# A fused attention and two-layer kernel: the last head alternates scores and values by key tile, and the first weights of both MLP layers are split behind the attention

## The chip, the cores and the metric

The kernel runs on one core of a Trainium2 chip. The metric is the device time of one execution in microseconds (us), lower is better.

## What is computed

All arrays are fp32; batch 2, sequence 768, 8 heads of 64 features, so 16 heads in all and a model width of 512.

```
# attention, per head; q_bucket, k_bucket: 6 sign bits of q @ proj and k @ proj
scores = where(q_bucket == k_bucket, q @ k.T / sqrt(64), -1e9)
attn = exp(scores - max); attn /= sum(attn) + 1e-9
x = attn @ v                                   # heads side by side: (2, 768, 512)
# mixer with a Fourier transform and an MLP
u = x + real(fft(fft(x, axis=1), axis=2))
x = u + relu(layernorm(u) @ w_ch1) @ w_ch2     # w_ch1 512x2048, w_ch2 2048x512
# gated layer
h = gelu(x @ w_in); u, v = halves of h
x = x + (u * (w_sg @ (layernorm(v) * g_ln) + b_sg)) @ w_out
```

Matrices are multiplied in two rounded parts: an upper part (the fp32r copy that ScalarE makes, names with H) and a lower part (source minus upper, names with L, made by VectorE or GpSimd). A product is three matmuls: upper by upper, upper by lower, lower by upper.

## The kernel before

**Engines and order.** Each engine has its own instruction stream, written out by hand, and semaphores join them. The attention is a pipeline over heads: `times` runs `one_time(it, u)` for each head (the middle ones in a hardware loop, the last four, heads 13 to 16 of the counter, written out), and in each time an engine works at several heads at once (`t.has(n)`, `t.head(n)`: the head n ahead). The last two heads (14 and 15) are `late`: their values are computed in another shape (L969 to L972: for each key tile and each of six query tiles one matmul with the exponentials as weights and the values with a column of ones as 65 columns, so that the sums come with them), and GpSimd sums no exponentials for them.

**A head on TensorE.** `scores(t, 0, kt)` (L943) makes for key tile kt two halves of 384 queries in two banks, two matmuls each. Each half waits until ScalarE's `exponentials` (L1417) has read the bank's last scores. `values(t, 0, part)` (L955) multiplies the exponentials of key tiles 2 part and 2 part + 1 with the values; it waits for the exponentials of both and raises `pv_step` at its end, on which ScalarE waits before it writes the exponentials of even tiles (there are four slots). In the last head's time (15) the order on TensorE is: scores 0, scores 1, values of head 14 part 2, scores 2, values part 0, scores 3, scores 4, values part 1, scores 5; the last part of the values stands in time 16.

**First weights.** W1 (w_ch1) and W2 (w_ch2) are loaded in pairs by SP (`load_w1`, `load_w2`) into two slots each. For pair 0 ScalarE makes the upper parts in time 14: `weights_hi(0)` (three copies, 1024 elements per partition in all) behind exponentials 4, and `w2_upper(0)` (1024 elements) behind exponentials 5. GpSimd makes the lower parts in the same time: `first_weights_lower` (L650, three subtractions) and `w2_lower(0)` (L656), behind `weight_sums(1)` and ahead of `finish_head` of head 13 and of the transfers of the Fourier tables T1L, T2H and T2L in time 15. SP's `load_w1(2)` waits for `w1_lo` 3, the end of these three; `load_w2(1)`, `load_w1(3)` and `load_w2(2)` stand behind it in the same queue.

**Behind the attention.** VectorE folds the tokens and features of each batch's halves (passes n = 0 to 3, `fold_tokens`, `fold_features`, `fold_mirrored`), ScalarE rounds the result (`fold_hi(n)`: yHL and the small z0H), VectorE subtracts (`fold_lo(n)`: yHL and z0L, L1908 and L1910). TensorE's first transform (`transform_group`, groups 0 to 3 for batch 0, 4 to 7 for batch 1) waits for both; its results are rounded by ScalarE (`transformed_hi`, GH) and VectorE (`transformed_lo`, GL), mirrored (MH, ML) and transformed again (`second_transform`). VectorE adds the residual, takes the statistics, GpSimd the reciprocal deviation (`reciprocal_deviation`, L761), VectorE normalises (`normalise`, L2053), TensorE transposes, and ScalarE and VectorE round again for the pairs of the MLP (`plain_product`, `product`, `second`). ScalarE's loop over the batches (L1615 to L1632) does for batch 0: four `transformed_hi`, `mirrored`, `fold_hi(2)`, `fold_hi(3)`.

Of the kernel before, what the change touches and what calls it, by code (L numbers as in the profile page):

```python
# [10 lines left out]
HEADS = B * H  # L11
# [5 lines left out]
T = S // P  # L17
# [44 lines left out]
def mixer_kernel(nc, q, k, v, proj, w_ch1, w_ch2, w_in, g_ln, w_sg, b_sg, w_out,  # L62
                 t1_hi, t1_lo, t2_hi, t2_lo, out):
    with ExitStack() as ctx:
# [184 lines left out]
        EXP_FREE = 2  # L249
# [12 lines left out]
        def late(t, ahead):  # L262

            return not t.looped and t.head(ahead) >= HEADS - 2

        def out_bank(t, ahead):
            return SUM_BANK if late(t, ahead) and t.head(ahead) == HEADS - 1 else PV_BANK
# [326 lines left out]
        def _(pool):  # L594
# [55 lines left out]
            def first_weights_lower():  # L650
                for i, rows in enumerate(w1_parts(0)):
                    pool.wait_ge(w1_hi, i + 1)
                    pool.tensor_tensor(M1["W1L"][:, 0, rows, :, :], w1_source(0, i), rd(M1["W1H"][:, 0, rows, :, :]),
                                       ALU.subtract).then_inc(w1_lo, 1)
# [74 lines left out]
            def one_time(it, u):  # L729
                t = Time(it, u)  # L730
                if not t.looped and t.head(0) == HEADS - 2:
                    load_first_table(A["T1H"], t1_hi)
                if not t.looped and t.head(0) == HEADS - 1:
                    pool.wait_ge(rows_in, 32 * (HEADS - 1))
                    load_first_table(A["T1L"], t1_lo)
                    load_second_tables()
                if t.has(0) and not late(t, 0):
                    sum_exponentials(t, 0, 0)
                if t.has(-1):
                    fill_head(t, -1)  # L740
                if t.has(1):
                    split_lower(t, 1)
                if t.has(0) and not late(t, 0):
                    sum_exponentials(t, 0, 1)
                    sum_exponentials(t, 0, 2)
                    sum_exponentials(t, 0, 3)
                if t.has(1):
                    matches(t, 1)
                if t.has(0) and not late(t, 0):
                    sum_exponentials(t, 0, 4)  # L750
                if not t.looped and t.head(0) == HEADS - 2:
                    weight_sums(1)
                    first_weights_lower()
                    w2_lower(0)
                if t.has(-1):
                    finish_head(t, -1)

# [22 lines left out]
                    pool.tensor_tensor(M2["WinL"][:, c // 2, cols], R2["WinR"][:, c // 2, cols],  # L780
                                       rd(M2["WinH"][:, c // 2, cols]), ALU.subtract).then_inc(win_lo, 1)

            for block in range(2):
                reciprocal_deviation(0, block)
            for n in range(NP):
                if n and n + 1 < NP and not plain(n + 1):
                    weight_sums(n + 1)
# [56 lines left out]
        def _(pe):  # L844
# [107 lines left out]
                    mm(dst, A["kP"][0:KFULL, s, tile(kt)], A["qP"][0:KFULL, s, half(a)], True, False)  # L952
                    mm(dst, A["kX"][:, s, tile(kt)], A["qX"][:, s, half(a)], False, True).then_inc(st_rdy, 1)

            def values(t, ahead, part):  # L955
                g, s, bank = t.head(ahead), t.slot(ahead), out_bank(t, ahead)
                if part == 0:
                    pe.wait_ge(v_in[s], 32 * t.turn(ahead) + 32)
                    if bank == PV_BANK:
                        pe.wait_ge(mean_done, g + MEAN_FREE)  # L960
                    else:
                        pe.wait_ge(pv_out, g - 1 + OUT_FREE)
                    pe.wait_ge(vsum_step, g + 1)
                    if is_first(t, ahead):
                        pe.wait_ge(max_done, T + 5)
                    mm(PS[:, bank, MEAN_AT:MEAN_AT + D], ones[:, :], A["vsum"][:, s, :], True, True)
                pe.wait_ge(exp_done, 2 * T * g + 4 * part + 4 + EXP_FREE)
                for kt in (2 * part, 2 * part + 1):
                    if late(t, ahead):  # L969
                        for j in range(T):  # L970
                            last = mm(PS[:, bank, j * (D + 1):(j + 1) * (D + 1)], A["E"][:, e_slot(t, ahead, kt), tile(j)],
                                      A["vn"][:, s, kt, :], False, kt == T - 1, skip_group_check=True)  # L972
                    else:
                        for a in range(2):
                            last = mm(PS[a * D:(a + 1) * D, bank, 0:HALF], A["vn"][:, s, kt, 0:D],
                                      A["E"][:, e_slot(t, ahead, kt), half(a)], kt == 0, kt == T - 1)
                last.then_inc(pv_step, 1)

            def denominators(t, ahead):
                g = t.head(ahead)  # L980
# [100 lines left out]

            def one_time(it, u):
                t = Time(it, u)
                if t.has(0):
                    scores(t, 0, 0)
                if t.has(2):
                    hash_bits(t, 2, 1)
                if t.has(1):
                    scores_for_max(t, 1, 3)
                if t.has(0):  # L1090
                    scores(t, 0, 1)
                if t.has(-1):
                    values(t, -1, 2)
                if t.has(1):
                    scores_for_max(t, 1, 4)
                if t.has(0):
                    scores(t, 0, 2)
                if t.has(3):
                    transposes(t, 3)
                if t.has(1):  # L1100
                    scores_for_max(t, 1, 5)
                if t.has(0):
                    values(t, 0, 0)
                    scores(t, 0, 3)
                if t.has(2):
                    scores_for_max(t, 2, 0)
                if t.has(-1) and not late(t, -1):
                    denominators(t, -1)
                if t.has(0):
                    scores(t, 0, 4)  # L1110
                if t.has(3):
                    hash_bits(t, 3, 0)
                if t.has(1):
                    max_rows(t, 1)
                if t.has(2):
                    scores_for_max(t, 2, 1)
                if t.has(0):
                    values(t, 0, 1)
                    scores(t, 0, 5)
                if t.has(2):  # L1120
                    scores_for_max(t, 2, 2)
                if t.has(-1) and not late(t, -1):
                    turn_back(t, -1)
# [279 lines left out]
        def _(act):  # L1403
# [127 lines left out]
            def one_time(it, u):  # L1531
                t = Time(it, u)
                if t.has(0):
                    exponentials(t, 0)
                if t.has(2):
                    low_rows(t, 2, 1)
                if t.has(0):
                    exponentials(t, 1)
                if not t.looped and t.head(0) == HEADS - 1:
                    fold_hi(0)  # L1540
                if t.has(2):
                    mask_rows(t, 2, 0)
                if t.has(-1) and not late(t, -1):
                    raw_output(t, -1)
                if t.has(2):
                    mask_rows(t, 2, 1)
                if t.has(3):
                    upper_keys(t, 3)
                if t.has(0):
                    exponentials(t, 2)  # L1550
                if t.has(3):
                    upper_queries(t, 3)
                if t.has(1):
                    split_upper(t, 1)
                if t.has(0):
                    exponentials(t, 3)
                if t.has(-1) and not late(t, -1):
                    raw_sums(t, -1)
                if t.has(0):
                    exponentials(t, 4)  # L1560
                if t.has(1):
                    rows_of_maximum(t, 1)
                if not t.looped and t.head(0) == HEADS - 2:
                    weights_hi(0)
                if t.has(3):
                    low_rows(t, 3, 0)
                if t.has(0):
                    exponentials(t, 5)
                if not t.looped and t.head(0) == HEADS - 2:
                    w2_upper(0)  # L1570
                if not t.looped and t.head(0) == HEADS:
                    fold_hi(1)

# [41 lines left out]
            for b in range(B):  # L1615
                for p in range(2):
                    for pair in range(2):
                        transformed_hi(b, p, pair)
                        if b and 2 * p + pair < 3:
                            weights_hi(1, (2 * p + pair,))  # L1620
                mirrored(b)
                if b + 1 == B:
                    for n in range(T):
                        un_copy(n, 4 + n % 4)
                        if n == TH - 1:
                            un_hi(0, 0)
                            un_hi(0, 1)
                    un_hi(0, 2)
                    un_hi(0, 3)
                if b + 1 < B:  # L1630
                    fold_hi(2 * b + 2)
                    fold_hi(2 * b + 3)  # L1632

            def x_hi(b, j):
                act.wait_ge(xt_rdy, b * T + j + 1)
# [689 lines left out]
```

## Time and profile before

| | us |
|---|---|
| three runs | 722.94, 723.13, 726.05 |
| median | 723.13 |
| the profiled execution | 722.94 |
| its span, first to last instruction | 721.1 |

| engine | busy us | share of the span |
|---|---|---|
| TensorE (matmul) | 708.7 | 98% |
| VectorE | 477.6 | 66% |
| ScalarE | 381.2 | 53% |
| GpSimd | 353.0 | 49% |

The page divides the span by engine and by stage. A row of the timeline has the start in us, the busy time in us, the engine, the line, the operation, out<-in, the shapes and how many operations are merged; in brackets stands the idle time ahead of it and what ended it. Almost all matmuls are recorded at L846, the helper `mm`. The attention takes the first 258 us, the Fourier stage follows to about 298, then the MLP's pairs and the gated layer.

### The profile page before, as it was taken

The numbers are of one execution on the slowest core, as the hardware profiler recorded it, in microseconds if no ns is written. First come the engines' busy times: TensorE is split into PE (matmuls) and PEld (weight loads), VectorE is DVE, ScalarE is ACT, GpSimd is POOL, SyncE is SP. The second block draws the span as 40 slices with busy tenths as digits, with TensorE's granted clock in tenths as the row PEclk, the third lists the DMA queues.
The fourth block names the chain that finished last, engine by engine and source line by source line (L and its number), as shares of the span: only waits on it lengthen the run. The fifth ranks groups of instructions, "written<-read, shape, count | busy, mean of one in ns | idle before, by whom it ended". The sixth has DMA issues, their size and how long they took to land.

```text
span 721.1 us, 11703 instructions
## 1 busy us (share of the span) xinstructions
PE 708.7 (98%) x3865; PEld 584.0 (81%) x3865; DVE 477.6 (66%) x698; ACT 381.2 (53%) x707; POOL 353.0 (49%) x351
## 2 busy tenths in 40 slices
PE   8999999999999999999999999999999999999998
PEld 7766667666666899988888888999998888888886
DVE  8878787878786799976555677544434775347533
ACT  5778887888784634554444445444542554025300
POOL 4678788878887910224633152536633355005400
PEclk9999999999999999999999999999999999999999
DMA  5233232323233230131111122722003000010001
GB/s 120 56 77 80 57 77 62 82 55 77 61 91 126 67 120 1 31 87 58 60 60 59 58 59 71 255 84 60 30 2 145 1 1 0 30 59 0 1 15 73
DMA packets 71076, 45.18 MB, mean 63 GB/s; under 512 B 44997, under 2 KB 61561, under 8 KB 70521
## 3 DMA queue, kind: packets, MB, share of 16 engines
q1 hardware_dynamic: 69656, 40.99, 20.8%
q0 software_dynamic: 576, 3.43, 1.4%
q8 instruction: 26, 0.43, 0.3%
q10 hardware_dynamic: 800, 0.20, 0.1%
q14 instruction: 18, 0.14, 0.1%
HBM read 35.42 MB, written 3.15 MB: 53 GB/s over the span
## 4 chain that ended last, share of the span: by engine, by line
PE 89%; DVE 6%; ACT 2%; POOL 1%; issue 1%; DMA 1%; SPq 0%; ACTq 0%; DVEq 0%; POOLq 0%
PE PS L846 84%; DVE un L2053 2%; DVE mneg L1817 1%; PE PS L875 1%; PE PS L1135 1%; PE PS L1306 1%; PE PS L1352 1%; PE PS L1297 1%; ACT E L1425 1%; PE PS L992 1%; DVE st L2041 0%; DVE W1L L2086 0%; DMA qk<-in_q_dram 0%; DVE ops L1809 0%; DVE hL L2102 0%
## 5 line engine op out<-in xcount | busy, mean ns | idle before, releaser
L846 PE MATMUL PS<-ops 98*128 98x384 f32 (+1 forms) x576 | 133.6, 358 | 2.6 <-ACT E L1425 1.1
L846 PEld LDWEIGHTS PS<-ops 98*128 98x128 f32 (+1 forms) x576 | 95.6, 189 | 42.7 <-ACT E L1425 20.0
L1817 DVE TENSOR_REDUCE mneg<-PS 128x1 f32<-128x768 f32 x96 | 91.4, 956 | 37.3 <-PE PS L846 36.5
L1425 ACT ACTIVATE E<-PS 128x384 f32<-128x384 f32 x192 | 83.4, 486 | 42.4 <-PE PS L846 41.7
L674 POOL TENSOR_TENSOR esum<-esum,E 128x768 f32<-128x768 f32 x56 | 102.7, 1833 | 2.8 <-ACT E L1425 0.3
L659 POOL TENSOR_TENSOR W2L<-W2R,W2H 128x1024 fp32r<-128x1024 f32 x16 | 38.9, 2428 | 112.2 <-ACT W2H L1405 112.2
L2102 DVE SCALAR_TENSOR_TENSOR hL<-pre,hH 128x384 fp32r<-128x384 f32 x42 | 43.8, 1042 | 51.1 <-ACT hH L1669 51.1
L846 PE MATMUL PS<-BH,W1H 128*128 128x384 f32 x228 | 76.8, 337 | 0.3 <-DVE hL L2102 0.2
L846 PE MATMUL PS<-BH,W1L 128*128 128x384 f32 x228 | 76.9, 337 | 0.0
L846 PE MATMUL PS<-BL,W1H 128*128 128x384 f32 x228 | 76.1, 334 | 0.0
L846 PE MATMUL PS<-W2H,hH 128*128 128x512 f32 x192 | 75.4, 393 | 0.0
L846 PE MATMUL PS<-W2H,hL 128*128 128x512 f32 x192 | 74.9, 390 | 0.0
L846 PE MATMUL PS<-W2L,hH 128*128 128x512 f32 x192 | 74.8, 390 | 0.0
L846 PE MATMUL PS<-E,vn 128*64 128x384 f32 x336 | 63.5, 499 | 0.0
L1669 ACT ACTIVATE hH<-pre 128x384 fp32r<-128x384 f32 x42 | 22.1, 526 | 58.7 <-PE PS L846 52.2
L846 PEld LDWEIGHTS PS<-BH,W1H 128*128 128x128 f32 x228 | 42.8, 188 | 3.5 <-DVE hL L2102 1.0
L846 PEld LDWEIGHTS PS<-BL,W1H 128*128 128x128 f32 x228 | 42.8, 188 | 2.3
L846 PEld LDWEIGHTS PS<-BH,W1L 128*128 128x128 f32 x228 | 42.8, 188 | 0.0
L846 PEld LDWEIGHTS PS<-W2H,hL 128*128 128x128 f32 x192 | 36.0, 188 | 7.7
L1405 ACT ACTIVATE part<-PS 128x384 f32<-128x384 f32 x56 | 27.3, 488 | 25.3 <-PE PS L846 25.3
L846 PEld LDWEIGHTS PS<-W2L,hH 128*128 128x128 f32 x192 | 36.0, 188 | 5.3
L846 PEld LDWEIGHTS PS<-W2H,hH 128*128 128x128 f32 x192 | 36.0, 188 | 5.2
(217 smaller groups left out, 1583.9 us busy)
## 6 DMA issues: line engine op xcount, KB each, us to landing
W1R<-in_moe_w_ch_dram SPq DMA_DIRECT2D x32, 256.0 KB, 3.1
W2R<-in_moe_w_ch_dram SPq DMA_DIRECT2D x32, 256.0 KB, 2.9
ops<-ops SPq DMA_DIRECT2D x30, 192.0 KB, 2.8
qk<-in_k_dram SPq DMA_DIRECT2D x32, 96.0 KB, 2.4
vn<-in_v_dram SPq DMA_DIRECT2D x32, 96.0 KB, 2.5
out_dram<-X SPq DMA_DIRECT2D x12, 256.0 KB, 2.0
qk<-in_q_dram SPq DMA_DIRECT2D x30, 96.0 KB, 2.5
WsgR<-in_moe_w_sg_dram SPq DMA_DIRECT2D x1, 2304.0 KB, 8.5
```

Source lines behind the costliest of these rows:

```text
L659: pool.tensor_tensor(M1["W2L"][:, s, :, :], M1["W2R"][:, s, :, :], rd(M1["W2H"][:, s, :, :]), ALU.subtract).then_inc(w2_lo, 1)
L674: pool.tensor_tensor(dst[:, :], first, A["E"][:, e_slot(t, ahead, kt), :], ALU.add).then_inc(esum_step, 1)
L846: return pe.matmul(dst, lhs, rhs, start=start, stop=stop, **kw)
L875: last = pe.transpose(PS[:, PREP_BANK + a, tile(c)], A["qk"][:, t.slot(ahead, 2), a * TH + c, :], ident[:, :])
L992: last = pe.transpose(PS[:, SUM_BANK, tile(c)], A["outT"][:, tile(c)], ident[:, :])
L1135: last = pe.transpose(PS[:, bank, tile(kt)], M1["un"][:, N % T, tile(kt)], ident[:, :])
L1405: return act.activation(dst, src, ACT.Copy, scale=scale)
L1425: act.activation(A["E"][:, e_slot(t, 0, kt), half(a)], PS[:, ST_BANK + a, 0:HALF], ACT.Exp, scale=EXP_SCALE).then_inc(exp_done, 1)
L1669: act.activation(M1["hH"][:, quarter, :], src, ACT.Relu).then_inc(hhi_done, 1)
L1817: dve.tensor_reduce(A["mneg"][:, s, j:j + 1], PS[:, bank:bank + 2, 0:HALF], AX.XY, ALU.max, negate=True).then_inc(max_done, 1)
L2053: dve.tensor_scalar(M1["un"][:, c, :], X[:, N, :], M1["mv"][:, c, 0:1], M1["rstd"][:, c:c + 1], ALU.subtract, ALU.mult).then_inc(un_done, 1)
L2102: dve.scalar_tensor_tensor(M1["hL"][:, quarter, :], src, 0.0, rd(M1["hH"][:, quarter, :]), ALU.max, ALU.subtract).then_inc(hlo_done, 1)
```

## The change

TensorE gets an order of its own for the last head (`last_head`), in which values go by single key tiles; `values` takes the tiles to work at, waits for the exponentials of the last of them, and raises `pv_step` only behind the second of a part. Time 16 has no values left on TensorE. ScalarE's `weights_hi(0)` and `w2_upper(0)` move from time 14 to behind `fold_hi(3)`. GpSimd's `first_weights_lower` moves from time 14 to behind the attention, ahead of the first reciprocal deviation, and `w2_lower(0)` to between the first and the second.

```diff
@@ -263,6 +263,9 @@
 
             return not t.looped and t.head(ahead) >= HEADS - 2
 
+        def is_last(t):
+            return not t.looped and t.head(0) == HEADS - 1
+
         def out_bank(t, ahead):
             return SUM_BANK if late(t, ahead) and t.head(ahead) == HEADS - 1 else PV_BANK
 
@@ -750,8 +753,6 @@
                     sum_exponentials(t, 0, 4)
                 if not t.looped and t.head(0) == HEADS - 2:
                     weight_sums(1)
-                    first_weights_lower()
-                    w2_lower(0)
                 if t.has(-1):
                     finish_head(t, -1)
 
@@ -780,8 +781,10 @@
                     pool.tensor_tensor(M2["WinL"][:, c // 2, cols], R2["WinR"][:, c // 2, cols],
                                        rd(M2["WinH"][:, c // 2, cols]), ALU.subtract).then_inc(win_lo, 1)
 
-            for block in range(2):
-                reciprocal_deviation(0, block)
+            first_weights_lower()
+            reciprocal_deviation(0, 0)
+            w2_lower(0)
+            reciprocal_deviation(0, 1)
             for n in range(NP):
                 if n and n + 1 < NP and not plain(n + 1):
                     weight_sums(n + 1)
@@ -952,9 +955,9 @@
                     mm(dst, A["kP"][0:KFULL, s, tile(kt)], A["qP"][0:KFULL, s, half(a)], True, False)
                     mm(dst, A["kX"][:, s, tile(kt)], A["qX"][:, s, half(a)], False, True).then_inc(st_rdy, 1)
 
-            def values(t, ahead, part):
+            def values(t, ahead, part, tiles=(0, 1)):
                 g, s, bank = t.head(ahead), t.slot(ahead), out_bank(t, ahead)
-                if part == 0:
+                if part == 0 and tiles[0] == 0:
                     pe.wait_ge(v_in[s], 32 * t.turn(ahead) + 32)
                     if bank == PV_BANK:
                         pe.wait_ge(mean_done, g + MEAN_FREE)
@@ -964,8 +967,8 @@
                     if is_first(t, ahead):
                         pe.wait_ge(max_done, T + 5)
                     mm(PS[:, bank, MEAN_AT:MEAN_AT + D], ones[:, :], A["vsum"][:, s, :], True, True)
-                pe.wait_ge(exp_done, 2 * T * g + 4 * part + 4 + EXP_FREE)
-                for kt in (2 * part, 2 * part + 1):
+                pe.wait_ge(exp_done, 2 * T * g + 4 * part + 2 * tiles[-1] + 2 + EXP_FREE)
+                for kt in (2 * part + n for n in tiles):
                     if late(t, ahead):
                         for j in range(T):
                             last = mm(PS[:, bank, j * (D + 1):(j + 1) * (D + 1)], A["E"][:, e_slot(t, ahead, kt), tile(j)],
@@ -974,7 +977,22 @@
                         for a in range(2):
                             last = mm(PS[a * D:(a + 1) * D, bank, 0:HALF], A["vn"][:, s, kt, 0:D],
                                       A["E"][:, e_slot(t, ahead, kt), half(a)], kt == 0, kt == T - 1)
-                last.then_inc(pv_step, 1)
+                if tiles[-1]:
+                    last.then_inc(pv_step, 1)
+
+            def last_head(t):
+                scores(t, 0, 0)
+                scores(t, 0, 1)
+                values(t, -1, 2)
+                scores(t, 0, 2)
+                values(t, 0, 0, (0,))
+                scores(t, 0, 3)
+                values(t, 0, 0, (1,))
+                scores(t, 0, 4)
+                values(t, 0, 1, (0,))
+                scores(t, 0, 5)
+                values(t, 0, 1, (1,))
+                values(t, 0, 2)
 
             def denominators(t, ahead):
                 g = t.head(ahead)
@@ -1081,6 +1099,9 @@
 
             def one_time(it, u):
                 t = Time(it, u)
+                if is_last(t):
+                    last_head(t)
+                    return
                 if t.has(0):
                     scores(t, 0, 0)
                 if t.has(2):
@@ -1089,7 +1110,7 @@
                     scores_for_max(t, 1, 3)
                 if t.has(0):
                     scores(t, 0, 1)
-                if t.has(-1):
+                if t.has(0):
                     values(t, -1, 2)
                 if t.has(1):
                     scores_for_max(t, 1, 4)
@@ -1560,14 +1581,10 @@
                     exponentials(t, 4)
                 if t.has(1):
                     rows_of_maximum(t, 1)
-                if not t.looped and t.head(0) == HEADS - 2:
-                    weights_hi(0)
                 if t.has(3):
                     low_rows(t, 3, 0)
                 if t.has(0):
                     exponentials(t, 5)
-                if not t.looped and t.head(0) == HEADS - 2:
-                    w2_upper(0)
                 if not t.looped and t.head(0) == HEADS:
                     fold_hi(1)
 
@@ -1630,6 +1647,8 @@
                 if b + 1 < B:
                     fold_hi(2 * b + 2)
                     fold_hi(2 * b + 3)
+                    weights_hi(0)
+                    w2_upper(0)
 
             def x_hi(b, j):
                 act.wait_ge(xt_rdy, b * T + j + 1)
```

## Rows read from the trace of the kernel before

**Rows 1.** The page, busy time, share of the span and instructions by engine.

```profile
PE 708.7 (98%) x3865; PEld 584.0 (81%) x3865; DVE 477.6 (66%) x698; ACT 381.2 (53%) x707; POOL 353.0 (49%) x351
```

**Rows 2.** Chain of waits, 238 to 262: start, length, what.

```profile
241.04 0.95 ACT W2H L1405
...
250.09 0.50 ACT E L1425
```

**Rows 3.** Timeline of TensorE, last head.

```profile
240.81 0.94 PE L846 MATMUL PS<-ops 98*128 98x384 f32 x4
242.42 1.00 PE L846 MATMUL PS<-ops 98*128 98x384 f32 x4 [0.67 <-ACT E L1425]
...
249.46 0.94 PE L846 MATMUL PS<-ops 98*128 98x384 f32 x4
250.63 1.01 PE L846 MATMUL PS<-ops 98*128 98x384 f32 x4 [0.23 <-ACT E L1425]
251.48 2.79 PE L846 MATMUL PS<-vn,E 128*128 128x65 f32 x24
254.07 0.94 PE L846 MATMUL PS<-ops 98*128 98x384 f32 x4
255.63 2.89 PE L846 MATMUL PS<-vn,E 128*128 128x65 f32 x24 [0.61 <-ACT E L1425]
258.33 0.34 PE L846 MATMUL PS<-T1H,yHL 128*128 128x194 f32 x1
```

**Rows 4.** Timeline of ScalarE: the first weights, and the place behind fold_hi(3).

```profile
237.58 1.23 ACT L1405 ACTIVATE W1H<-W1R 128x512 fp32r<-128x512 f32 x3
...
240.93 1.06 ACT L1405 ACTIVATE W2H<-W2R 128x1024 fp32r<-128x1024 f32 x1
...
276.18 0.19 ACT L1405 ACTIVATE z0H<-fold 128x3 fp32r<-128x3 f32 x1
279.44 0.60 ACT L1405 ACTIVATE GH<-PS 128x2 fp32r<-128x2 f32 x2 [3.07 <-PE PS L846]
```

**Rows 5.** GpSimd's subtractions of W1: durations ns min/median/max, first and last start.

```profile
L653 POOL TENSOR_TENSOR W1L<-W1R,W1H x3: 732/1283/2250, 240.4 to 242.3; 128x256 fp32r<-128x256 f32 x2, 128x512 fp32r<-128x512 f32 x1
```

**Rows 6.** Timeline of GpSimd, 222 to 306.

```profile
238.19 1.43 POOL L646 TENSOR_TENSOR W1S<-W1S,W1R 128x256 f32<-128x256 f32 x1
...
249.47 0.86 POOL L623 TENSOR_TENSOR fill<-nomatch,vmean 128x384 f32<-128x384 f32 x1
```

**Rows 7.** Timeline of VectorE, 222 to 306.

```profile
237.56 1.47 DVE L1990 TENSOR_TENSOR Y<-Z 128x762 f32<-128x762 f32 x1
...
249.38 0.98 DVE L1910 TENSOR_TENSOR z0L<-Z,z0H 128x3 fp32r<-128x3 f32 x1
250.50 2.67 DVE L1981 TENSOR_TENSOR Z<-fold 128x768 f32<-128x768 f32 x2
...
273.72 0.94 DVE L1990 TENSOR_TENSOR Y<-fold 128x762 f32<-128x762 f32 x1
...
275.26 1.75 DVE L1908 TENSOR_TENSOR yHL<-Y,yHL 128x1536 fp32r<-128x1536 f32 x1
276.92 0.15 DVE L1910 TENSOR_TENSOR z0L<-Z,z0H 128x3 fp32r<-128x3 f32 x1
...
287.71 0.56 DVE L2000 TENSOR_TENSOR GL<-PS,GH 128x384 fp32r<-128x384 f32 x1 [0.83 <-ACT GH L1405]
```

**Rows 8.** Timeline of TensorE, the second batch's transform.

```profile
277.18 0.33 PE L846 MATMUL PS<-T1H,yHL 128*128 128x194 f32 x1
```

**Rows 9.** VectorE's normalisations: durations ns min/median/max, first and last start.

```profile
L2053 DVE TENSOR_SCALAR un<-X,mv,rstd x12: 536/1440/2681, 285.4 to 415.8; 128x512 f32<-128x512 f32 x12
```

**Rows 10.** Chain of waits, 220 to 310.

```profile
289.21 1.31 PE PS L1135 x12
```

**Rows 11.** Timelines of the DMA queue of SP and of GpSimd, 222 to 306.

```profile
260.60 0.93 SPq L479 DMA_DIRECT2D W1R<-in_moe_w_ch_dram  x2
...
303.57 0.74 POOL L643 TENSOR_TENSOR W1S<-W1R 128x256 f32<-128x256 f32 x1 [11.29 <-DVE W1L L2086]
```

## Prediction

> All times are of the profiled execution, in us from the start of its span unless marked ns.
>
> **What bounds the kernel now.** First the busy times of the page: TensorE is busy for 98% of the span, at a full granted clock, with VectorE at 66% and ScalarE at 53% [rows 1]. So a change is worth what it takes from TensorE's few idle places, less what it puts there. Next the chain of waits over the end of the attention. The reader is to look for pieces that aren't TensorE's: the split of W2's upper half on ScalarE stands on it with 0.95, and so do exponentials [rows 2]. Then TensorE's own timeline [rows 3]: the four score matmuls of a key tile and the value matmuls of two key tiles (24 instructions) alternate, and the places where a start is later than the work ahead of it explains are the idle ones. There are three in the last head: scores of tile 1 (idle 0.67), of tile 4 (0.23) and the last values (0.61), each released by ScalarE's exponentials. Behind 258.33 the Fourier stages run nearly without a gap up to 277.18.
>
> **Change 1, the last head's order.** Before, scores of tile 3 start at 249.46 and those of tile 4 at 250.63; a group of scores with what follows takes 0.85 (250.63 to 251.48) or about 0.80, so tile 4 starts 0.37 late. Scores of tile 5 start at 254.07 and the last values at 255.63, 0.76 late [rows 3]. Scores of a tile to the start of its first exponential take 0.63 (249.46 to 250.09), and two exponentials then hold the values until 1.56 behind the start of the scores (254.07 to 255.63) [rows 2, 3]. After the change one tile of values, half of 254.07 - 251.48 = 2.59, so 1.30, lies between any two groups of scores from tile 2 on. 0.80 + 1.30 = 2.10 is more than 1.56, so neither scores nor values wait any more. No instruction is added: the same 72 value instructions and 24 score matmuls run. What could cost is one more switch from scores to values (tile 3). No row shows a score group without a switch behind it in this head; between 0 and the 0.17 of one score matmul (a group of four in 0.80 less three more of them leaves little else) I take 0, as 0.80 and 0.85 already are groups with a switch. ScalarE's exponential of tile 4 waits for both value tiles 0 and 1; the second of these now stands ahead of the scores of tile 4, so it is no new wait. Gain: 0.37 + 0.76 = 1.13 (low 0.9, high 1.2).
>
> **Change 2a, the splits leave ScalarE and GpSimd in head 14.** The W2 copy stands in the chain from 241.04 to 241.99 and held the first exponential of the last head [rows 2]. Without it that exponential starts 0.63 behind the scores at 240.81, so at 241.44, ends 0.50 later, and scores of tile 1 start at 241.98 instead of 242.42 [rows 2, 3]. Gain 0.44 (0.3 to 0.5). The W1 copies (1.23 for three) lay in ScalarE's idle time [rows 4] and give nothing there. On GpSimd the sums and table transfers behind the removed subtractions come earlier; nobody waits for them late, so 0 on the path. GpSimd's fill and addition for head 14 come earlier too and no longer hold VectorE's z0L (0.98 instead of 0.15) and the sum behind it (2.67 for two that take 0.95 each) [rows 7]; how they block each other is told below. With the 0.44 that makes about 2 for VectorE against 1.57 for TensorE, so VectorE keeps up, and the whole gain of 1.57 reaches the Fourier stages.
>
> **Change 2b, where the splits go.** ScalarE: the three copies (1.23) and the W2 copy (1.06) follow fold_hi(3), whose last copy, of z0H, ends at 276.37, and the next work is released at 279.44 after 3.07 idle [rows 4]. 2.3 fits: 0 on ScalarE, and 1.5 at most if that cover were gone.
>
> GpSimd: three subtractions of W1 (512, 256 and 256 elements) and one of W2 (1024). The shortest and the middle of the three W1 rows are 732 and 1283 ns; the 2250 ns one waited [rows 5]. GpSimd was idle here, but VectorE is not, and the two block each other when VectorE reads two tensors of SBUF. The rows: the same VectorE subtraction takes 0.94 beside an idle GpSimd (273.72) and 1.47 at 237.56 beside a busy one; GpSimd's subtraction there (238.19), of 256 elements like the one of 732 ns [rows 5], takes 1.43. And the tiny z0L subtraction at 249.38, 0.15 elsewhere, took 0.98: GpSimd's fill was issued at 249.47, just as the VectorE operation ahead of z0L ended, got in between, and z0L ended with it [rows 6, 7]. So they take turns by whole instructions, and GpSimd gets in at the handover.
>
> This bears on one place of the critical path. TensorE starts the second batch's transform at 277.18 [rows 8] when VectorE's fold_lo(2) (275.26 to 277.01) and its z0L (276.92 to 277.07) are done [rows 7]. ScalarE's first W1 copy would start some 0.09 ahead of 276.37 (as its operations overlap in the rows), last 0.61 (half of the 1024 elements that take 1.23), and end at 276.89. GpSimd starts 0.04 to 0.08 later (TensorE starts 0.04 behind the exponential that ends at 250.59), so by 276.97, 0.04 ahead of the end of fold_lo(2). It then has the turn at 277.01, for 1.28 less 0.14 of overlap: until 278.15. z0L ends at 278.17 and TensorE starts at 278.28: 1.10 lost. ScalarE's copies and VectorE's fold_lo(2) both start behind the same VectorE operation (the one behind 273.72), so the shift by 1.57 doesn't move them against each other.
>
> By the Trainium skill, the page "Advanced Engine Details and Errata", section Mode Summary, GpSimd and VectorE instructions in a two-port mode block each other; the subtractions here are fp32 with two inputs and in no such mode, and by that rule alone z0L would not wait and the sum would be -1.57. The page "GPSIMD Engine Reference", section Key points, adds VectorE instructions with two SBUF inputs, and by that it is -0.47.
>
> What is late next: fold_lo(3) and its z0L wait for the other two subtractions in turn, some 1.6 for VectorE, so they end about 2.8 behind the new start of the transform; it needs them 45 matmuls behind its start, over 4 at 0.1 each. Then W2's subtraction (2.4) follows the first reciprocal deviation on GpSimd, just as VectorE's three normalisations are due (285.4). Those take 536 ns at least and 2681 at most [rows 9], the long ones while that subtraction runs. VectorE would end them about 290.3 instead of 286.9 (three of 0.54, less overlap), and GL of the last group follows at 290.9 instead of 288.3. VectorE had idled 0.83 ahead of it, and the transposes stand at 289.21 on TensorE, 1.1 later now [rows 10]. By my sum VectorE is 2.5 late where TensorE can bear about 2.6 (the mirrored halves), and 1.3 late at the first hidden quarters, where it can bear 1.3. So 0 is added, with thin margins; 0 to 1.5 as bounds (1.5: the subtraction's 2.4 less the idle 0.83).
>
> SP: load_w1(2) waits for GpSimd's first three subtractions, so it moves from 260.60 to about 280, with three more transfers queued behind it. Its first reader, GpSimd's sums at 303.57, waited for VectorE then [rows 11]; 20 us remain: 0.
>
> **Sum.** -0.44 - 1.13 + 1.10 + 0 = -0.47. The profiled execution took 722.94 with a span of 721.1, and the median of three is 723.13, 0.19 above it. So 722.47 for such an execution, 722.66 as a median: 722.7.
>
> **Rivals.**
> 1. z0L wins the handover. Then TensorE starts on time, GpSimd's first subtraction falls on the residual (which reads PSUM), and fold_lo(3) is late by 1.1 to 1.3 with room. VectorE is late behind W2's subtraction by about 1.9, of which TensorE feels 0.4. -1.57 + 0.4 = -1.17: 722.0. For it: the thin margin of 0.04. Against: the row at 249.38.
> 2. No blocking that matters: -1.57, so 721.6. Against: the rows of 1.47 and 0.98.
> 3. Slower: the moved W2 subtraction makes VectorE the bound of the second transform. Mechanism: normalisations blocked for 2.4, then the last GL, the mirrored copies and the first lower halves late in a row. Price up to 1.5 on top of -0.47: +1.0, 724.1. It decides from 0.47 of stall between 288 and 306. For it: margins of 0.1 in my sum. Against: VectorE idled 0.83 and more there.
> 4. The alternation doesn't fill what it should, because each switch between a 98-row and a 128-row operand costs: 1.13 shrinks to about 0.5, and the time is 723.3.
>
> **How the numbers follow.** Forecast 0.45; rival 1 0.2; rival 2 0.1; rival 3 0.17; rival 4 0.08. The range 721.3 to 724.3 takes in all these cases; what is left out is a stall I don't see. A difference of 0.5%, 3.6 us, is about what a measurement of this kernel can tell from no change, and no case reaches it: same 0.95; faster 0.02; slower 0.03, for a deeper pile-up behind VectorE.
>
> **What would show it.** In the changed trace: no idle time released by exponentials on TensorE from tile 2 of the last head on, and the first transform about 1.6 earlier (256.8); z0L of the third pass at about 1.2 instead of 0.15 and TensorE idle about 1.3 ahead of its second transform; the three normalisations starting with one of some 2.3; no wait of TensorE for them or for the mirrored copies. The prediction is wrong if the transform starts less than 1.3 earlier, if z0L keeps 0.15, or if TensorE waits over 0.3 in all between 280 and 306.

## The result, and the profile after

| | median us | runs |
|---|---|---|
| before | 723.12 | 20 |
| after | 721.75 (721.51 to 722.21) | 20 |

The ratio is 0.9981 with a 95% interval of 0.9975 to 0.9987: 1.4 us gained, less than the 0.5% that was called a difference, and clear of zero. The forecast was 722.7 in a range of 721.3 to 724.3. In each comparison one to four of the 20 to 29 runs of the kernel before took about 726, at a granted clock of 0.995 instead of 0.999 to 1.0; ratios and their intervals count them, medians hardly do, so differences of medians are read first in what follows. TensorE's busy time is the same and the span is 0.9 shorter. The profile's page after:

```profile
PE 708.6 (98%) x3865; PEld 584.6 (81%) x3865; DVE 478.8 (66%) x698; ACT 381.6 (53%) x707; POOL 355.7 (49%) x351
```

The helper `mm` is now line 849, ScalarE's exponentials 1446, its copies 1426, z0L 1929, the normalisation 2072. TensorE's timeline of the last head, which answers to [rows 3]:

```profile
241.12 0.93 PE L849 MATMUL PS<-ops 98*128 98x384 f32 x4
242.29 1.00 PE L849 MATMUL PS<-ops 98*128 98x384 f32 x4 [0.23 <-ACT E L1446]
243.13 2.79 PE L849 MATMUL PS<-vn,E 128*128 128x65 f32 x24
...
247.99 0.94 PE L849 MATMUL PS<-ops 98*128 98x384 f32 x4
248.77 1.45 PE L849 MATMUL PS<-vn,E 128*128 128x65 f32 x12
250.03 0.96 PE L849 MATMUL PS<-ops 98*128 98x384 f32 x4
250.82 1.45 PE L849 MATMUL PS<-vn,E 128*128 128x65 f32 x12
252.08 0.95 PE L849 MATMUL PS<-ops 98*128 98x384 f32 x4
252.86 4.13 PE L849 MATMUL PS<-vn,E 128*128 128x65 f32 x36
256.80 0.34 PE L849 MATMUL PS<-T1H,yHL 128*128 128x194 f32 x1
```

Value groups of one key tile (12 instructions) lie between the scores, and no bracket stands behind the scores of tile 1: no more waits for exponentials. This execution reached the last head 0.31 later than the one before (241.12 against 240.81), so stretches are compared, not clock times. From the first scores of the last head to the first transform it is 15.68 instead of 17.52.

What was given back shows behind the second batch's transform of the same kernel, in the groups in order of time. On ScalarE:

```profile
274.66 1.23 ACT L1426 ACTIVATE W1H<-W1R 128x512 fp32r<-128x512 f32 x3
275.80 1.04 ACT L1426 ACTIVATE W2H<-W2R 128x1024 fp32r<-128x1024 f32 x1
277.83 0.60 ACT L1426 ACTIVATE GH<-PS 128x2 fp32r<-128x2 f32 x2 [0.99 <-PE PS L849]
```

On GpSimd:

```profile
275.35 4.21 POOL L656 TENSOR_TENSOR W1L<-W1R,W1H 128x512 fp32r<-128x512 f32 x3 [14.27 <-ACT W1H L1426]
...
284.57 2.39 POOL L662 TENSOR_TENSOR W2L<-W2R,W2H 128x1024 fp32r<-128x1024 f32 x1
```

On VectorE:

```profile
273.64 1.75 DVE L1927 TENSOR_TENSOR yHL<-Y,yHL 128x1536 fp32r<-128x1536 f32 x1
275.31 0.15 DVE L1929 TENSOR_TENSOR z0L<-Z,z0H 128x3 fp32r<-128x3 f32 x1
...
275.98 2.28 DVE L1927 TENSOR_TENSOR yHL<-Y,yHL 128x1536 fp32r<-128x1536 f32 x1
278.18 0.70 DVE L1929 TENSOR_TENSOR z0L<-fold,z0H 128x3 fp32r<-128x3 f32 x1
...
284.89 3.26 DVE L2072 TENSOR_SCALAR un<-X,mv,rstd 128x512 f32<-128x512 f32 x3
288.08 0.54 DVE L2019 TENSOR_TENSOR GL<-PS,GH 128x384 fp32r<-128x384 f32 x1
```

On TensorE:

```profile
275.57 0.33 PE L849 MATMUL PS<-T1H,yHL 128*128 128x194 f32 x1
...
291.38 0.39 PE L849 MATMUL PS<-T2H,MH 128*128 128x256 f32 x1 [0.21 <-ACT ML L1426]
```

VectorE before, at the same two places:

```profile
277.60 1.75 DVE L1908 TENSOR_TENSOR yHL<-Y,yHL 128x1536 fp32r<-128x1536 f32 x1
...
285.43 1.45 DVE L2053 TENSOR_SCALAR un<-X,mv,rstd 128x512 f32<-128x512 f32 x3
```

The z0L that TensorE waits for took 0.15 as before [rows 7]; the forecast had it at about 1.2. fold_lo(3) and its z0L took 2.28 and 0.70 instead of 1.75 and 0.15 beside the W1 subtractions. The three normalisations took 3.26 instead of 1.45 while W2's subtraction ran, the GL of the last group followed at once where VectorE had idled 0.83 [rows 7], and the first mirrored tile found TensorE waiting. The start before it is at 290.89, and the tile's own at 291.38, 0.4 later than the spacing of 0.12 there.

The chain of waits tells the same. Before, TensorE alone stood on it from 277.18 to 289.21 [rows 8, 10]; after:

```profile
284.98 3.18 DVE un L2072 x3
288.16 0.47 DVE GL L2019
288.63 0.08 DVE GL L2021
288.70 0.02 issue
288.73 0.53 ACT MH L1426
```

The kernels' time by stretch of TensorE. A: first scores of the last head to the first transform. B: from there to the second batch's transform. C: from there to the first matmul of the MLP (BH,W1H). Each number is the difference of two starts in the kernel's profile; the last two columns are against the kernel before: the sum of A, B and C, and the difference of medians in the same comparison.

| kernel | A | B | C | sum | medians |
|---|---|---|---|---|---|
| before | 17.52 | 18.85 | 20.76 | | |
| after | 15.68 | 18.77 | 21.37 | -1.31 | -1.37 |
| order only | 16.12 | 19.93 | 20.75 | -0.33 | -0.36 |
| splits only | 17.09 | 18.85 | 21.36 | +0.17 | +0.23 |
| W2 subtraction ahead | 15.72 | 18.73 | 20.76 | -1.92 | -1.97 |
| small part first | 15.72 | 19.26 | 21.53 | -0.62 | -0.41 |
| W2 subtraction twice | 15.72 | 18.68 | 23.40 | +0.67 | +0.76 |
| only W2 moved | 15.72 | 19.32 | 21.55 | -0.54 | -0.55 |
| W1 behind the fold | 15.72 | 18.71 | 20.77 | -1.93 | -2.04 |

The stretches account for each difference of medians within 0.21.

How late VectorE may be shows in the same traces. The GL of the last group ends 11.16 behind the start of the second batch's transform before, 13.12 after, and 15.16 with W2's subtraction made twice; the first mirrored tile starts at 15.34, 15.81 and 17.85. So in the last two it starts 2.69 behind that GL, and before there were 1.49 more in hand: TensorE bears 1.49 of VectorE's lateness, and feels what goes beyond. After, VectorE is 1.96 late, of which the W1 subtractions make 1.08 (fold_lo(3) and its z0L) and W2's 1.81 (3.26 instead of 1.45), less the time that VectorE had idled.

### The profile page after: what moved, and what is told of

Read it like the earlier page. It is cut to its first block, busy times and chain, and to the rows that moved or that the text cites. A ratio compares the mean times of both kernels' runs of the same rounds, so it can differ in the third digit from the quotient of the medians.

```text
span 720.2 us, 11703 instructions
## 1 busy us (share of the span) xinstructions
PE 708.6 (98%) x3865; PEld 584.6 (81%) x3865; DVE 478.8 (66%) x698; ACT 381.6 (53%) x707; POOL 355.7 (49%) x351
## 4 chain that ended last, share of the span: by engine, by line
PE 87%; DVE 8%; ACT 1%; POOL 1%; issue 1%; DMA 1%; SPq 0%; ACTq 0%; DVEq 0%; POOLq 0%
PE PS L849 82%; DVE un L2072 3%; DVE mneg L1836 1%; PE PS L878 1%; DVE st L2060 1%; PE PS L1373 1%; PE PS L1327 1%; PE PS L1156 1%; PE PS L1010 1%; PE PS L1318 1%; DVE yHL L1927 1%; DVE X L2035 1%; DMA qk<-in_q_dram 0%; DVE W1L L2105 0%; DVE ops L1828 0%
```

## The experiments

Theory: the alternation and the W2 copy gain 1.84 ahead of the first transform, VectorE's folds must keep up, and 0.61 is given back since W2's subtraction on GpSimd blocks the normalisations. Rivals: the parts' gains simply add; what was given back comes from the W1 subtractions that hold fold_lo(3).

**One part at a time.** The changed kernel with the splits put back into head 14:

```diff
                 if not t.looped and t.head(0) == HEADS - 2:
                     weight_sums(1)
+                    first_weights_lower()
+                    w2_lower(0)
...
-            first_weights_lower()
-            reciprocal_deviation(0, 0)
-            w2_lower(0)
-            reciprocal_deviation(0, 1)
+            for block in range(2):
+                reciprocal_deviation(0, block)
...
+                if not t.looped and t.head(0) == HEADS - 2:
+                    weights_hi(0)
...
+                if not t.looped and t.head(0) == HEADS - 2:
+                    w2_upper(0)
...
-                    weights_hi(0)
-                    w2_upper(0)
```

> Only the last head's order is changed, the splits stay in head 14. Theory (the two parts need each other): TensorE starts the first transform 1.4 us earlier, but VectorE's folds come only 0.4 earlier, since GpSimd's subtractions, transfers and its late work for head 14 still hold them; TensorE then waits about 0.85 for the GL of the third group ahead of its second transform, and the kernel gains 0.5: about 722.6 us. Rival (the gains simply add): 1.4 gained, 721.7 us, and no wait of TensorE ahead of the second transform.

Measured: 722.76 against 723.12, ratio 0.9988 (0.9977 to 0.9999). TensorE reaches the first transform 1.40 earlier (A) and then waits ahead of its second transform. TensorE's timeline and VectorE's:

```profile
268.12 0.36 PE L849 MATMUL PS<-T2H,GH 128*128 128x256 f32 x1 [1.01 <-DVE GL L2023]
```

```profile
249.69 0.98 DVE L1931 TENSOR_TENSOR z0L<-Z,z0H 128x3 fp32r<-128x3 f32 x1
250.80 2.67 DVE L2002 TENSOR_TENSOR Z<-fold 128x768 f32<-128x768 f32 x2
...
267.36 0.55 DVE L2021 TENSOR_TENSOR GL<-PS,GH 128x384 fp32r<-128x384 f32 x1
```

The same GL in the kernel before:

```profile
267.37 0.55 DVE L2000 TENSOR_TENSOR GL<-PS,GH 128x384 fp32r<-128x384 f32 x1
```

The order alone gains 1.40 and gives 1.08 back in B: VectorE's folds have the same slow operations as before [rows 7], and GL of the third group starts 26.24 behind the first scores of the last head instead of 26.56, so VectorE gains only 0.32. The gains don't add.

The reverse, splits moved and the old order:

```diff
-                if is_last(t):
-                    last_head(t)
-                    return
...
-                if t.has(0):
+                if t.has(-1):
                     values(t, -1, 2)
```

> Only the splits are moved, the last head keeps its order. Theory: scores of tile 1 start 0.44 earlier, the waits of scores 4 (0.37) and of the last values (0.76) stay, and about 0.6 is given back behind the attention, 0.5 of it at the first mirrored tile of the second batch and ahead of it: 723.1 to 723.4 us. Rival (the moved work costs nothing): 722.7 us.

Measured: 723.35 against 723.12, ratio 0.9996 (0.9985 to 1.0007). A is 0.43 shorter and C 0.60 longer. The times of these two parts alone are at the edge of the noise (the interval of the first ends at 0.9999, that of the second holds 1), and the stretches say the same more sharply: -0.33 and +0.17 sum to -0.16 where both together gave -1.31, so about 1.2 belongs to the pair. It is TensorE's wait of 1.01 in the order-only kernel that the moved splits remove.

**Where the 0.61 went.** Only the place of one GpSimd instruction changes:

```diff
             first_weights_lower()
-            reciprocal_deviation(0, 0)
             w2_lower(0)
+            reciprocal_deviation(0, 0)
             reciprocal_deviation(0, 1)
```

> The changed kernel with GpSimd's W2 subtraction one place earlier, ahead of the first reciprocal deviation, where VectorE's operations read PSUM or are statistics. Theory (this subtraction blocks the three normalisations and nothing else delays the mirrored tiles): the normalisations take 1.45 together instead of 3.26, the wait of TensorE at the first mirrored tile (0.42) and the 0.1 ahead of it go, 721.2 us. Rival (VectorE is late from the W1 subtractions that hold fold_lo(3)): the wait stays at 0.3 or more, 721.7 us.

Measured: 721.15, ratio 0.9967 (0.9955 to 0.998). GpSimd and VectorE:

```profile
279.44 2.41 POOL L662 TENSOR_TENSOR W2L<-W2R,W2H 128x1024 fp32r<-128x1024 f32 x1
```

```profile
278.72 1.87 DVE L2035 TENSOR_TENSOR X<-PS,X 128x512 f32<-128x512 f32 x3
...
281.05 1.86 DVE L2060 BATCH_NORM_STATS2 st<-X 128x6 f32<-128x512 f32 x3
...
284.81 1.45 DVE L2072 TENSOR_SCALAR un<-X,mv,rstd 128x512 f32<-128x512 f32 x3
```

The subtraction of 2.41 (to 281.85) now lies beside residuals (one input in PSUM) and the first statistics (one input), which take the same as before: 1.87 for three, 1.86 for three. The normalisations take 1.45 again, C is back at 20.76, and TensorE waits nowhere in it, though fold_lo(3) is as late as in the changed kernel. So the W1 subtractions alone cost nothing, and the rival falls as the whole cause. It is not out as a part of it: W2's blocking by itself would make VectorE about 0.9 late (an estimate: 1.96 less 1.08), which is inside the 1.49 that TensorE bears. The two delays together make the wait; the changed kernel with only the W1 subtractions out of fold_lo(3)'s way wasn't run.

**The suspected cost doubled.** The subtraction of W2 is made twice, the second behind the first, joined by a semaphore of its own (`w2_extra`, declared ahead of this):

```diff
...
             reciprocal_deviation(0, 0)
+            pool.wait_ge(w2_hi, 1)
+            pool.tensor_tensor(M1["W2L"][:, 0, :, :], M1["W2R"][:, 0, :, :], rd(M1["W2H"][:, 0, :, :]),
+                               ALU.subtract).then_inc(w2_extra, 1)
+            pool.wait_ge(w2_extra, 1)
             w2_lower(0)
```

> The changed kernel with its W2 subtraction made twice on GpSimd, one behind the other at the same place. Theory (each holds VectorE's normalisations for its whole length): the three normalisations take about 5.4 together instead of 3.26, the GL of the last group comes 2.1 later and TensorE waits about 2.1 more: 723.9 us. Rival (GpSimd's work there is off the path, and the 0.6 given back has another cause): 721.8 us.

Measured: 723.72 against 722.96, ratio 1.001 (0.9998 to 1.0022): 0.76 above the kernel before, where the changed kernel in its own comparison was 1.37 below it. VectorE, then TensorE:

```profile
284.39 5.30 DVE L2076 TENSOR_SCALAR un<-X,mv,rstd 128x512 f32<-128x512 f32 x3
```

```profile
289.38 1.09 PE L1160 MATMUL PS<-ident,un 128*128 128x128 f32 x8 [1.86 <-DVE un L2076]
```

The normalisations take 5.30, and TensorE waits 1.86 for the second of them: C is 23.40, 2.03 more. The blocking costs in full once its slack is gone.

**The handover.** This asks why z0L kept its 0.15. The recorded start of a GpSimd operation is taken as the time when it asks, since its time grows when it has to wait. In the changed kernel GpSimd's first subtraction starts at 275.35 and fold_lo(2) ends at 275.39 (273.64 and 1.75). The parts of the first W1 are taken in another order, so that GpSimd asks earlier:

```diff
-        PLAIN_PARTS = (slice(4, 6), slice(0, 1), slice(6, 7))
+        PLAIN_PARTS = (slice(0, 1), slice(4, 6), slice(6, 7))
...
-                return (quarters[0], quarters[1][:, 0:1], quarters[1][:, 1:2])[i]
+                return (quarters[1][:, 0:1], quarters[0], quarters[1][:, 1:2])[i]
```

> The changed kernel with the parts of the first W1 taken in another order, a 256-element part ahead of the 512-element one, so that ScalarE's first copy ends 0.2 us earlier and GpSimd asks for its first subtraction about 0.24 us ahead of the end of fold_lo(2) instead of 0.04. Theory (GpSimd gets the turn at the end of a VectorE operation only if it asked early enough; 0.04 was too late): z0L takes about 0.7 instead of 0.15, TensorE starts the second batch's transform 0.55 later, 722.3 us. Rival (z0L follows fold_lo(2) without giving a turn): z0L stays at 0.15, 721.8 us.

Measured: 722.55 against 722.96, ratio 0.9989 (0.9978 to 0.9999). GpSimd, VectorE, TensorE:

```profile
274.78 4.31 POOL L656 TENSOR_TENSOR W1L<-W1R,W1H 128x256 fp32r<-128x256 f32 x3 [14.05 <-ACT W1H L1426]
```

```profile
273.28 1.75 DVE L1927 TENSOR_TENSOR yHL<-Y,yHL 128x1536 fp32r<-128x1536 f32 x1
274.95 0.69 DVE L1929 TENSOR_TENSOR z0L<-Z,z0H 128x3 fp32r<-128x3 f32 x1
```

```profile
275.74 0.33 PE L849 MATMUL PS<-T1H,yHL 128*128 128x194 f32 x1 [0.67 <-issue]
```

GpSimd asked 0.25 ahead of the end of fold_lo(2) (275.03), got the turn, and z0L took 0.69; B is 0.49 longer than in the changed kernel, and C 0.16; the time came out above the theory's 722.3. So the mechanism of the forecast exists; 0.04 ahead it didn't act, 0.25 ahead it did.

A later place of the changed kernel's trace narrows this down. Two VectorE subtractions follow each other (the first alone, then both), and GpSimd asks 0.10 ahead of the end of the first (448.39):

```profile
447.70 0.69 DVE L2105 TENSOR_TENSOR W1L<-W1R,W1H 128x512 fp32r<-128x512 f32 x1
```

```profile
447.70 1.02 DVE L2105 TENSOR_TENSOR W1L<-W1R,W1H 128x512 fp32r<-128x512 f32 x2
```

```profile
448.29 2.70 POOL L662 TENSOR_TENSOR W2L<-W2R,W2H 128x1024 fp32r<-128x1024 f32 x1 [14.11 <-ACT W2H L1426]
```

The second VectorE subtraction isn't held, and it is GpSimd that waits: 2.70 instead of 2.39. That is also how the turn passes: with 2.39 of its own, GpSimd began at 448.60, 0.12 ahead of the recorded end of VectorE's second (448.72). If every VectorE subtraction lets go 0.12 ahead of its recorded end, fold_lo(2) let go at about 275.27 in the changed kernel, before GpSimd asked at 275.35, and at about 274.91 in this run, after GpSimd asked at 274.78. This estimate fits all three places. It was not tried by moving the asking time further.

**Only W2's splits moved.** W1's are back in head 14 on both engines, and W2's subtraction stands ahead of the deviation:

```diff
                     weight_sums(1)
+                    first_weights_lower()
...
-            first_weights_lower()
-            reciprocal_deviation(0, 0)
             w2_lower(0)
-            reciprocal_deviation(0, 1)
+            for block in range(2):
+                reciprocal_deviation(0, block)
...
+                if not t.looped and t.head(0) == HEADS - 2:
+                    weights_hi(0)
...
-                    weights_hi(0)
```

> The faster version with W1's splits put back into head 14 on both engines; only W2's are moved, and its subtraction stands ahead of the first reciprocal deviation. Theory (it is GpSimd's 6.5 us of subtractions in head 14 that held VectorE's folds; 4.2 of them are back): the first transform starts as early as in the changed kernel, since ScalarE's W2 copy is what held the exponentials, but VectorE's fold of the first batch ends 0.5 later, and TensorE waits up to 0.3 ahead of its second transform: 721.2 to 721.6 us. Rival (it is all GpSimd's late transfers and additions, which come 4.2 later again): TensorE waits about 0.9 there, 722.1 us.

Measured: 722.41 against 722.96, ratio 0.999 (0.9981 to 0.9998), slower than the theory's range and than the rival. The wait ahead of the second transform came as a part of it (B is 0.55 longer than after; the bracket below says 0.40), but C is 0.18 longer than even in the changed kernel. TensorE, GpSimd and VectorE:

```profile
266.63 0.36 PE L849 MATMUL PS<-T2H,GH 128*128 128x256 f32 x1 [0.40 <-DVE GL L2022]
...
286.17 0.35 PE L849 MATMUL PS<-T2H,GH 128*128 128x256 f32 x1 [0.63 <-issue]
```

```profile
275.90 2.39 POOL L662 TENSOR_TENSOR W2L<-W2R,W2H 128x1024 fp32r<-128x1024 f32 x1 [14.69 <-ACT W2H L1426]
```

```profile
276.10 3.80 DVE L1928 TENSOR_TENSOR yHL<-Y,yHL 128x1536 fp32r<-128x1536 f32 x1
```

What I had missed: without the W1 copies ahead of it W2's subtraction starts at 275.90, just ahead of fold_lo(3), and holds it for its whole 2.4: 3.80 instead of 2.28. VectorE is then late for the second batch's second transform: its third GL there ends at 286.07, 0.10 ahead of the start at 286.17, which makes it the likely cause of the 0.63, though the bracket names no releaser. One long subtraction there is worse than three short ones that give turns.

**Is the lateness of fold_lo(3) free?** In the version with W2's subtraction ahead of the deviation, GpSimd's subtractions wait until fold_lo(3) is done (`ylo_done` 8):

```diff
+            pool.wait_ge(ylo_done, 8)
             first_weights_lower()
             w2_lower(0)
             reciprocal_deviation(0, 0)
```

> The version with the W2 subtraction ahead of the first reciprocal deviation, and GpSimd's subtractions start only when fold_lo(3) is done. Theory (VectorE's fold_lo(3) and its z0L were 1.1 late without TensorE waiting for them): they take 1.75 and 0.15 again, VectorE is up to 1.1 earlier, TensorE starts nothing earlier, 721.1 us. Rival (that lateness cost time too): 720.6 us or less.

> The changed kernel once more, beside the version with the W2 subtraction ahead on the same chip. Both theories: 721.7 us here; if the place of that subtraction matters as told, 0.6 more than that version.

> The version with the W2 subtraction ahead of the first reciprocal deviation once more, beside the changed kernel. Theory: 721.1 us, 0.6 less than the changed kernel. Rival (the first difference was chance): the same time as the changed kernel.

Measured in one comparison: 721.02 with the wait (ratio 0.9969, 0.9959 to 0.998), 721.65 for the changed kernel (0.9978, 0.997 to 0.9987), 721.03 with W2's subtraction ahead (0.9969, 0.9959 to 0.998). In the first of these, GpSimd and VectorE:

```profile
277.41 2.68 POOL L656 TENSOR_TENSOR W1L<-W1R,W1H 128x512 fp32r<-128x512 f32 x3 [16.80 <-DVE z0L L1930]
280.06 2.38 POOL L662 TENSOR_TENSOR W2L<-W2R,W2H 128x1024 fp32r<-128x1024 f32 x1
```

```profile
275.52 1.75 DVE L1928 TENSOR_TENSOR yHL<-Y,yHL 128x1536 fp32r<-128x1536 f32 x1
277.18 0.15 DVE L1930 TENSOR_TENSOR z0L<-fold,z0H 128x3 fp32r<-128x3 f32 x1
...
279.58 1.87 DVE L2061 BATCH_NORM_STATS2 st<-X 128x6 f32<-128x512 f32 x3
```

fold_lo(3) is 1.1 less late, GpSimd's three take 2.68 instead of 4.22, and the time is the same. So that lateness is free here, where W2's subtraction no longer adds to it. The statistics, too, take what they took without GpSimd, with its W2 subtraction beside most of them. The version with W2's subtraction ahead is about 0.6 below the changed kernel in both comparisons (721.15 against 721.75, 721.03 against 721.65), and is the fastest here together with this one. The intervals of their ratios to the kernel before overlap; the runs of the last comparison, 721.5 to 721.97 against 720.93 to 721.57, overlap little.

## Why the prediction was right or wrong

The time lay in the range and on the side of the forecast, and the gain was 1.37 where 0.47 was forecast. The range says little for the forecast, as it took in the rivals too. Of the three signs of being wrong that the prediction names, two came: z0L kept 0.15, and TensorE waited more than 0.3 between 280 and 306. Rival 1 (z0L wins the handover, fold_lo(3) 1.1 late, TensorE feels 0.4 of it; 722.0, chance 0.2) is what happened, in its mechanism and nearly in its sizes.

- **W2's copy leaves ScalarE, 0.44: right.** The starts of scores 0 and 1 lie 1.17 apart instead of 1.61, and the splits-only kernel shortens A by 0.43.
- **The alternation, 1.13: mechanism right, a quarter too small.** From scores 1 to the transform it is 14.51 instead of 15.91: 1.40. I took 0.80 to 0.85 for a score group and a third of the values' time from a group behind a wait; without waits the groups of tiles 3 to 5 take 0.78, 0.79 and 0.78 (2.35 against 2.45), and the values 7.78 against 7.94. Single starts in the two traces divide this 0.27: about 0.17 lay behind the two waits (0.06 in the scores of tile 4, and 0.16 instead of 0.06 from the first to the second of the last values). Some 0.07 comes from the new order itself: two groups of 12 values between scores take 1.26 each, where the group of 24 took 2.59. So one more switch cost nothing, and rival 4 falls.
- **VectorE keeps up with TensorE: right in its sum, wrong in a term, and decisive.** The forecast was that VectorE gains about 2. Its GL of the third group starts 24.62 behind the first scores of the last head instead of 26.56: 1.94. But z0L of the first batch, which was to fall from 0.98 to 0.15, took 0.95, as GpSimd's addition had asked early and got in ahead of it:

```profile
247.53 2.34 POOL L634 TENSOR_TENSOR X<-X,fill 128x384 f32<-128x384 f32 x1
```

```profile
248.94 0.95 DVE L1929 TENSOR_TENSOR z0L<-Z,z0H 128x3 fp32r<-128x3 f32 x1
```

The sum behind it fell to 1.83 as forecast, and what z0L kept was made good by the fold and fold_lo ahead of it (1.75 and 1.81 instead of 2.00 and 2.13), which the forecast hadn't counted: that the total came out is luck. The order-only kernel shows the price of a VectorE that doesn't keep up: 1.0.
- **z0L loses the handover, 1.10: the step that failed.** GpSimd asked when I said, 0.04 ahead of the end of fold_lo(2), and z0L took 0.15. The row I leaned on (0.98 at 249.38) let GpSimd's fill in at about the same moment, but there z0L had lost its turn behind table transfers, additions and fill that came without a pause; here GpSimd came from idle. By the estimate above fold_lo(2) had let go before GpSimd asked; the row at 249.38 doesn't follow from it, as fill too asked later than z0L started (249.47), unless the issue of the transfer just ahead of it on GpSimd held z0L, which no run shows. That the blocking exists at this place is shown by the small-part-first kernel.
- **No loss at W2's subtraction: wrong, 0.61 in C.** Here the term that was mis-sized is VectorE's lateness ahead of the normalisations. The forecast had fold_lo(3) and its z0L end about 2.8 behind the start of the transform; they end 3.31 behind it (278.88 against 275.57), 0.5 later, and the forecast's margin was 0.1. The other parts held: the first normalisation took 2.35 where some 2.3 was forecast, and TensorE bore 1.49, the forecast's 2.6 less the 1.10 that was to be lost ahead of it. The missing 1.10 is not the reason: in the small-part-first kernel z0L did take 0.69 and TensorE came 0.5 later, and still its first mirrored tile starts 15.88 behind the transform, against 15.81 in the changed kernel and 15.34 before. A delay at z0L moves VectorE with TensorE and gives no slack. Rival 1 had this part as 0.4. Rival 3's mechanism (W2's subtraction makes VectorE the bound) is thus real, together with the W1 subtractions; its price here was 0.61, not 1.5.
- **0 on ScalarE and on SP: right.** ScalarE still idled 0.99 behind its copies, and load_w1(2) was issued at 279.64 (forecast 280) without an engine waiting for it.

The Trainium skill, page "Advanced Engine Details and Errata", section Mode Summary, has GpSimd instructions and VectorE instructions in a two-port mode block each other. Read as the only case of blocking, as one branch of the prediction took it, that would let two-input fp32 subtractions pass unhindered; fold_lo(3) at 2.28 and at 3.80 against 1.75 contradict this reading. The Trainium skill's page "GPSIMD Engine Reference", section Key points, names contention also for VectorE instructions with two SBUF inputs, and these numbers agree with it.

## What to carry to other kernels

Work that is moved to an idle place of its own engine still lands beside another engine's work. Place GpSimd's long two-input operations where VectorE reads PSUM or takes statistics, not where it reads two SBUF tensors or normalises from SBUF: moving one instruction by one place was worth 0.6 us here. And where TensorE gets faster, look at once for the engine that was just keeping up; here the new order alone gained 0.36, and 1.37 with the splits out of VectorE's way. When two delays of an engine off the path are each smaller than what the path can bear, add them up: 1.08 was free here, and with W2's blocking on top TensorE lost 0.6.

## What the runs showed of the hardware that I had not expected

- Whether a waiting GpSimd operation gets in between two VectorE operations depends on when it asked: 0.25 ahead of the recorded end of the first it did (z0L 0.69), 0.04 and 0.10 ahead it did not (0.15, and GpSimd's own time 2.70 instead of 2.39).
- Statistics from one SBUF tensor were not held (1.87 for three with a GpSimd operation of 2.38 beside most of them, 1.86 without), while normalisations, also from one SBUF tensor, were: 5.30 for three beside two GpSimd operations of 2.4, where one alone takes 0.54.
- Behind a wait TensorE's groups took 0.06 to 0.1 longer than in an unbroken stream. The first mirrored tile shows it too: behind its wait the next start follows after 0.23 instead of 0.12.
